# Eight more block multiplications of the first product by seven, behind an attention that is packed more tightly

**Profiler page.** How to read it: one execution, slowest core, us unless ns; L and a number is a source line. 1 busy time by engine, 2 the same in 40 slices (tenths; PEclk the granted TensorE clock), 3 DMA queues, 4 the chain that set the end, 5 groups by cost and what they waited for, 6 DMA issues and landing times.

```text
span 1565.5 us, 25376 instructions
## 1 busy us (share of the span) xinstructions
PE 1558.7 (100%) x9150; PEld 1544.1 (99%) x9150; DVE 1124.1 (72%) x1829; ACT 826.3 (53%) x1448; POOL 248.3 (16%) x356
## 2 busy tenths in 40 slices
PE   8999999999999999999999999999999999999999
PEld 7999999999999999999999999999999999999999
DVE  8766566666666877877879767667667986876874
ACT  6766568666667543443445654344356643443442
POOL 7746348635400000000000000000000000000000
PEclk9999999999999999999999999999999999999999
DMA  9366469466527445245245542442448645245231
GB/s 293 129 226 222 162 225 328 172 219 226 199 101 250 149 157 165 83 157 173 80 152 173 218 162 101 142 162 101 142 169 286 203 146 187 89 131 190 91 112 41
DMA packets 173950, 262.79 MB, mean 168 GB/s; under 512 B 16640, under 2 KB 153856, under 8 KB 173824
## 3 DMA queue, kind: packets, MB, share of 16 engines
q1 hardware_dynamic: 173824, 261.16, 49.7%
HBM read 154.14 MB, written 106.95 MB: 167 GB/s over the span
## 4 chain that ended last, share of the span: by engine, by line
PE 98%; DMA 1%; DVE 0%; SPq 0%; issue 0%; ACT 0%; POOL 0%; POOLq 0%
PE bank L918 45%; PE bank L786 25%; PE bank L941 22%; PE bank L740 2%; PE bank L753 1%; PE bank L778 1%; PE bank L777 1%; PE bank L776 1%; PE bank L775 1%; DMA wi_raw<-moe_w_in 0%; DMA v_raw<-v_rest 0%; PE bank L758 0%; PE bank L816 0%; SPq L363 0%; DVE wi_lo L1330 0%
## 5 line engine op out<-in xcount | busy, mean ns | idle before, releaser
L918 PE MATMUL bank<-gf,f_hi 128*128 128x384 f32 x2688 | 681.8, 334 | 0.0
L918 PEld LDWEIGHTS bank<-gf,f_hi 128*128 128x128 f32 x2688 | 484.9, 188 | 0.3 <-DVE u_b L1382 0.3
L918 PE MATMUL bank<-gf,f_lo 128*128 128x384 f32 x1344 | 448.9, 334 | 0.0
L1061 ACT ACTIVATE gf<-b 128x768 fp32r<-128x768 f32 x336 | 278.6, 845 | 262.0 <-PE bank L918 176.2
L1369 DVE TENSOR_TENSOR gf<-b,gf 128x768 fp32r<-128x768 f32 x336 | 314.1, 951 | 43.4 <-ACT gf L1061 43.4
L941 PE MATMUL bank<-xf,w_hi 128*128 128x384 f32 x1344 | 341.0, 334 | 0.0
L786 PE MATMUL bank<-x_hi,wi_hi 128*128 128x384 f32 x752 | 254.2, 338 | 1.1 <-DVE g_st L1450 1.1
L918 PEld LDWEIGHTS bank<-gf,f_lo 128*128 128x128 f32 x1344 | 252.3, 188 | 0.0
L786 PE MATMUL bank<-x_hi,wi_lo 128*128 128x384 f32 x752 | 251.5, 334 | 0.0
L786 PE MATMUL bank<-x_lo,wi_hi 128*128 128x384 f32 x752 | 251.4, 334 | 0.0
L941 PEld LDWEIGHTS bank<-xf,w_hi 128*128 128x128 f32 x1344 | 242.7, 188 | 0.3 <-DVE u L1544 0.3
(11 more groups left out here) (106 smaller groups left out, 1464.2 us busy)
## 6 DMA issues: line engine op xcount, KB each, us to landing
b<-g_dram SPq DMA_DIRECT2D x192, 384.0 KB, 4.1
g_dram<-g_st SPq DMA_DIRECT2D x192, 192.0 KB, 2.6
g_dram<-c_st SPq DMA_DIRECT2D x192, 192.0 KB, 1.9
s_dram<-su_s SPq DMA_DIRECT2D x24, 512.0 KB, 2.9
k_raw<-k SPq DMA_DIRECT2D x32, 288.0 KB, 3.8
q_sb<-q SPq DMA_DIRECT2D x48, 192.0 KB, 3.4
y_dram<-o_st SPq DMA_DIRECT2D x48, 192.0 KB, 1.9
x_raw<-y_dram SPq DMA_DIRECT2D x24, 384.0 KB, 5.1
```

The source lines that it names most:

```text
L918: last = mm(dst[:, 0:H], w[:, 2 * i + kt, cols], x[:, half, kt, :], start=q_ < 3 and i == 0 and kt == 0 and h == 0, stop=q_ >= 4 and i == ...
L1061: copy(gf[layer][r % GRING][:, 0], unit_source(n)[:, 2 * i:2 * i + 2, :], ACT.Copy).then_inc(gf_hi, 1)
```

**Timings so far.**

| what | before |
|---|---|
| time, median of 3 (lowest to highest) | 1567.22 us (1566.86 to 1567.84) |
| span of the profiled execution | 1565.5 us |
| TensorE busy | 1558.7 us (100%), 9150 matmuls |
| VectorE busy | 1124.1 us (72%) |
| ScalarE busy | 826.3 us (53%) |
| GpSimd busy | 248.3 us (16%) |

**Computes.**

```python
def _attn_ref(q, k, v):                      # q, k, v: (8, 8, 576, 64)
    k_p = k.reshape(B, H, Sp, 8, D).mean(axis=3)   # Sp = 72
    v_p = v.reshape(B, H, Sp, 8, D).mean(axis=3)
    scores = scale * np.matmul(q, k_p.transpose(0, 1, 3, 2))
    scores = scores - np.max(scores, axis=-1, keepdims=True)
    attn = np.exp(scores)
    attn = attn / (np.sum(attn, axis=-1, keepdims=True) + 1e-09)
    return np.matmul(attn, v_p)

def _moe_ref(x, w_in, w_out):                # x: (4608, 512), w_in: (512, 2048), w_out: (2048, 512)
    h = x @ w_in
    g = np.where(h >= 1, h, np.where(h <= -1, 0.0, (h + 1) ** 2 / 4))
    return g @ w_out

def _moe2_ref(x, w_in, w_out):
    r = np.maximum(x @ w_in, 0.0)
    return (r * r) @ w_out
```

**Modification.** The first product keeps 8 chunks in the plain form (128 slots) and makes the last 4 chunks, two supers of 8 tiles of hidden units, by the seven block products that the third product already used; both layers share that code. The attention has to be done within the 128 slots, so from pair 10 on two pairs are started every 5 slots. Its outputs for the last 16 pairs go to DRAM and come back as block operands. The subtraction of the greatest score moves from VectorE into the bias of six exponentials for each pair on ScalarE. The activation of the block products takes two ScalarE passes and one VectorE pass for each block. The low parts of the first forms of w_out move from GpSimd to VectorE, and the weight sums grow from 24 to 32 loads, the last 12 of them after the slots.

```diff
-    SLOTS = NC * NF
     SUPERS = NC // 2
+    PLAIN = 8
+    SLOTS = PLAIN * NF
+    APART = PLAIN * HP
     JPS = SUPERS * JP
     UNITS = 28
     ALL = SUPERS * UNITS
-    SUMS = 3 * JP
+    EARLY_SUMS, SUMS = 2 * JP + 4, 4 * JP
+    X_AT, X_AFTER = (0, 1, 2, 3, 0, 2, 3, 1), {4: 0, 5: 2, 6: 3, 7: 1}
+    SUMS_FROM, SUMS_EACH = 14, 5
+    BEGIN = (PLAIN // 2, 0)
+    N0 = [one * JP for one in BEGIN]
...
+        def turn(a):
+
+            return 19 + 5 * ((a - BY_TWOS) // 2)
+
         def pairs_at(g, step):
 
 
-
-
-            first = {4: 1, 5: 4, 6: 7, 7: 9}
-            by_twos = (-2, 1, 2, 6, 7, 9, 10), (-2, 4, 5, 6, 8, 9, 10)
-
-            scores_at = {5: 1}
-
-            def begin(a):
-                return first.get(a, 4 * (a - 5))
+            first = {4: 1, 5: 4, 6: 7, 7: 9, 8: 12, 9: 16}
+            alone = dict(scores=0, top=1, exp=1, normal=2, transposes=3, high=4, low=4, values=5, tokens=6)
+            even = dict(scores=0, top=1, exp=1, normal=2, transposes=5, high=6, low=6, values=8, tokens=9)
+            odd = dict(scores=0, top=1, exp=2, normal=3, transposes=5, high=6, low=7, values=8, tokens=9)
 
             def taken_at(a):
                 if a >= BY_TWOS:
-                    return begin(a - a % 2) + by_twos[a % 2][step] + (step == 0 and a < BY_TWOS + 2)
-                if step == 0:
-                    return begin(a) + scores_at.get(a, 0 if a <= 2 * HP else -1)
-                return begin(a + 1 if step > 4 and a % 2 == 0 else a) + step
-
-            return [a for a in range(HP, PAIRS) if taken_at(a) == g and (a > HP or step > 2)]
+                    return turn(a) + (odd if a % 2 else even)[step]
+                if step == "scores":
+                    return first[a] + {5: 1, 9: -1}.get(a, 0)
+                return first[a + 1 if step in ("values", "tokens") and a % 2 == 0 else a] + alone[step]
+
+            return [a for a in range(HP, PAIRS) if taken_at(a) == g
+                    and (a > HP or step not in ("scores", "top", "exp", "normal"))]
...
+        def due(a):
+
+            return turn(a) + 2 * (a % 2) if a >= BY_TWOS else 4 * a - 21
 
         def key_slot(m):
 
-            return 4 * need(m) - (25 if m < 8 else 29 if m % 2 else 27)
+            return due(need(m)) - (4 if m < 8 else 7 if m % 2 else 6)
...
+                u, r = divmod(g - SUMS_FROM, SUMS_EACH)
+                if r == 0 and 0 < u <= EARLY_SUMS:
+                    store_sum(u - 1)
+                if r == 0 and 0 <= u < EARLY_SUMS:
                     load_sum(u)
-                if 0 <= u < SUMS and r == 3:
-                    store_sum(u)
-                for f in range(4):
-                    if g == 76 + 4 * f:
-                        for i in range(4):
-                            load_form(0, f, i)
-                n = g - SLOTS + 22
-                if n == 0:
-                    sp.wait_ge(s_full, PAIRS)
-                    sp.wait_ge(k_pooled, KPAIRS)
-                    sp.wait_ge(v_pooled, KPAIRS)
-                    sp.wait_ge(su_out, 16 * SUMS)
-                if n == 8:
-                    sp.wait_ge(h_full, SLOTS - NF)
-                if 0 <= n < 12:
-                    load_b_part(0, ("11", "12", "22")[n // 4], n % 4)
-                elif 12 <= n < 20:
-                    f = n // 4 + 1
-                    sp.wait_ge(h_full, SLOTS - NF + 4 * (f - 3))
-                    load_form(0, f, n % 4)
-                elif 20 <= n < 22:
-                    sp.wait_ge(h_full, SLOTS - 4)
-                    load_form(0, 6, 2 * n - 40)
-                    load_form(0, 6, 2 * n - 39)
+                if g == SLOTS - 14:
+                    load_w(0, 0)
+                    load_x(0, BEGIN[0])
+                if g == SLOTS - 12:
+                    load_w(0, 1)
+                if g == SLOTS - 9:
+                    load_w(0, 2)
+                if g == SLOTS - 7:
+                    load_w(0, 3)
+                if g == SLOTS - 6:
+                    load_w(0, 4)
+                if g == SLOTS - 3:
+                    load_w(0, 6)
...
-            second_product(0)
-            for n in range(0, JPS, 2):
-                for i in range(7):
-                    for m in (n, n + 1):
-                        tile_ready(i, m)
-                        product(i, m)
-            second_product(1)
+                    pe.wait_ge(c22_made, quad(layer, n) + 1)
+
+            for layer in range(2):
+                for n in range(N0[layer], JPS, 2):
+                    for i in range(7):
+                        for m in (n, n + 1):
+                            tile_ready(layer, i, m)
+                            product(layer, i, m)
+                second_product(layer)
...
             def exps(a):
-                act.wait_ge(s_below, a + 1)
-                probs = prob[a % 2][:, :, :]
-                copy(probs, probs, ACT.Exp, scale=Dh ** -0.5 / POOL).then_inc(s_exp, 1)
+                act.wait_ge(s_top, a + 1)
+                if a >= 2:
+                    act.wait_ge(t_full, a - 1)
+                for n in range(2 * NT):
+                    t, h = divmod(n, 2)
+                    last = copy(prob[a % 2][:, t, h * G:(h + 1) * G], s_ps[a % 2][:, n * G:(n + 1) * G],
+                                ACT.Exp, bias=negmax[a % 2][:, n:n + 1])
+                last.then_inc(s_exp, 1)
...
+                if a >= APART:
+                    n = a - APART
+                    if n >= GST:
+                        act.wait_ge(x_out[n % GST], 16 * (n // GST))
+                    copy(x_st[n % GST][:, :], pv_bank(a), ACT.Copy).then_inc(x_staged, 1)
+                    return
...
+                for i, at_slot in enumerate((11, 10, 8, 8, 7, 6, 6)):
                     if g == SLOTS - at_slot:
-                        block_high(n)
-                for n, at_slot in enumerate((6, 5, 4, 3, 2, 2, 1, 1)):
+                        tokens2_high(0, BEGIN[0], i)
+                for p, at_slot in ((0, 9), (1, 5), (2, 3), (3, 1)):
                     if g == SLOTS - at_slot:
-                        form_high(0, 4 + n // 4, n % 4)
+                        w_high(0, p)
...
+            def z11(n):
+                z = c_st[n % 2][0]
+                act.wait_ge(product_done, product_count(0, n, 4))
+                c_free(0, n, 0)
+                copy(z[:, :], xa_ps[n % 2][:, 0:H], ACT.Relu, bias=half_sb[:, 0:1], scale=0.5).then_inc(z11_made, 1)
+                act.wait_ge(z11_made, n - N0[0] + 1)
+                copy(z[:, :], z[:, :], ACT.Square).then_inc(z11_ready, 1)
+
+            def z22(n):
+                z = u3[n % 2]
+                act.wait_ge(c22_made, quad(0, n) + 1)
+                copy(z[:, :], c_st[n % 2][3][:, :], ACT.Relu, bias=half_sb[:, 0:1], scale=0.5).then_inc(z22_made, 1)
+                act.wait_ge(z22_made, n - N0[0] + 1)
+                copy(z[:, :], z[:, :], ACT.Square).then_inc(z22_ready, 1)
+
+            def z21(n):
+                z = p1[n % 2]
+                act.wait_ge(c21_made, quad(0, n) + 1)
+                copy(z[:, :], c_st[n % 2][2][:, :], ACT.Relu, bias=half_sb[:, 0:1], scale=0.5).then_inc(z21_made, 1)
+                act.wait_ge(z21_made, n - N0[0] + 1)
+                copy(z[:, :], z[:, :], ACT.Square).then_inc(z21_ready, 1)
+
+            def z12(n):
+                z = u2[n % 2]
+                act.wait_ge(c12_made, quad(0, n) + 1)
+                copy(z[:, :], c_st[n % 2][1][:, :], ACT.Relu, bias=half_sb[:, 0:1], scale=0.5).then_inc(z12_made, 1)
+                act.wait_ge(z12_made, n - N0[0] + 1)
+                copy(z[:, :], z[:, :], ACT.Square).then_inc(z12_ready, 1)
...
-            def below(a):
+            def greatest(a):
 
                 src = s_ps[a % 2][:, 0:NT * KEYS].rearrange("p (n k) -> p n k", k=G)
                 dve.wait_ge(s_full, a + 1)
-                if a:
-                    dve.wait_ge(s_below, a)
-                vec.tensor_reduce(top[:, :], src, AX_X, ALU.max).then_inc(s_top, 1)
-                dve.wait_ge(s_top, a + 1)
                 if a >= 2:
-                    dve.wait_ge(t_full, a - 1)
-                vec.tensor_tensor(by_head(prob[a % 2][:, :, :]), src,
-                                  top[:, :].unsqueeze(2).broadcast_to([P, 2 * NT, G]), ALU.subtract)\
-                    .then_inc(s_below, 1)
+                    dve.wait_ge(s_exp, a - 1)
+                vec.tensor_reduce(negmax[a % 2][:, :], src, AX_X, ALU.max, negate=True).then_inc(s_top, 1)
...
+                tokens(0, BEGIN[0], {SLOTS - 11: ((0, 1),), SLOTS - 10: ((0, 2), (1, 0)), SLOTS - 9: ((1, 1), (0, 3)),
+                                     SLOTS - 8: ((0, 4), (1, 2)), SLOTS - 7: ((1, 3),), SLOTS - 6: ((1, 4),),
+                                     SLOTS - 5: ((1, 5), (1, 6))}.get(g, ()))
+                for p, at_slot in ((0, 7), (1, 4), (2, 2)):
                     if g == SLOTS - at_slot:
-                        block_low(n)
```

(131 more changed lines are left out.)

853 lines of the change are left out of this document (448 added, 405 removed).

**Effect.** Run time stayed within half a per cent, up by 0.46%.

| | before | changed |
|---|---|---|
| time, median (lowest to highest) | 1567.53 us (1566.86 to 1568.94) | 1575.01 us (1574.07 to 1575.69) |
| ratio, with its 95% interval | | 1.0046 [1.0031, 1.0060] |
| span of the profiled execution | 1565.5 us | 1572.7 us |

A forecast was written before the change was run, and what follows sets the result against it. TensorE was taken to bound the kernel, busy for 1558.7 of 1565.5 us. The terms 1567.2 - 16.6 + 1.5 + 6 + 1 gave 1559 us, range 1552 to 1566.

The forecast's parts named there:

- The saving: First product, two supers from 384 to 336 matmuls each: 96 matmuls go, at 0.173 us, 16.6 us saved.
- The packed attention: Attention's middle, two pairs in 5 slots instead of 8: VectorE and ScalarE 75 to 80% busy, waits 1 to 2 us.
- The block products of the first product: Its two supers: VectorE has 59 and about 61 us of work against TensorE's 58, so TensorE waits 6 us.
- The end of the slots: Last 11 slots before the block products: ScalarE full, 25 us of work in 23; 1 us lost at the seam.
- The second product: Stage after the block products: queue orders let a few microseconds slip into it; no separate term in the sum.
- The sum: Whole kernel: 16.6 us saved, 1.5, 6 and 1 us given back, from 1567.2 to 1559 us.
- The one sentence for the other side: VectorE and ScalarE idle 10 to 15% in 140 saturated us, attention misses slots: over 20 us lost, 1572; slower 0.10.
- its second condition: In the case for 1572 us: the attention misses its slots as well; no size of its own.

**Why the prediction was wrong.**

- The saving. Forecast: 96 matmuls at 0.173 us, 16.6 us. That was right. With the order in ScalarE's and VectorE's queues changed, the block products of the first product took 116.5 us, which is 672 matmuls at 0.1733 us, and with the queues reordered at the end of the slots and of the second product too, the kernel ran in 1559.6 us, with all of the change's work in it. That this is the forecast figure of 1559 is chance: the forecast held 8.5 us of losses for other reasons.
- The packed attention. Forecast: 1 to 2 us of waits at 75 to 80% busy engines. Right in its size, though VectorE was busy only 70% (ScalarE 77%): TensorE's matmuls stood 1.2 and 0.6 us apart at two places, 61 and 80 us, and nowhere else after the first 35 us wider than 0.4 us until the last slots, which makes 1.5 us above the normal 0.17.
- The block products of the first product. Forecast: VectorE full, 59 and 61 us of work for its two supers (pairs of token chunks) against TensorE's 58 each, hence 6 us lost. The reason was wrong and the size too small: 10.6 us were lost. VectorE was busy for 97 of 116 us. With its clips cut to 16 of 384 columns, 17 us less work, the stage was only 1.1 us shorter; with nothing removed and only ScalarE's and VectorE's preparatory pieces put elsewhere in their queues, all 10.6 us came back, with VectorE busy for 106.0 of 116.5 us. The main cause of the measured outcome is this order: pieces for later stages stood in front of the work that TensorE needed next. In ScalarE's queue the first of them stood idle for 4.8 us while its load was under way, and the activation behind started 4.7 us after its input was made. That ScalarE's queue counts here more than VectorE's is read from this timeline; the runs moved pieces in both. The reordering alone took the kernel from 1575.0 to 1564.2 us, past the kernel before (1567.9 in those runs). The failing step was to add up VectorE's busy time against 58 us and to read the sum as the danger; what should have been asked is what each queue has in front of the piece that TensorE needs next, and when that piece's input arrives.
- The end of the slots. Forecast: 1 us, with ScalarE full (25 us of work in 23). Measured: 3.0 us in four gaps, with ScalarE busy for 20.5 of the last 25 us. The term was mis-sized, and ScalarE wasn't full. Splitting two weight tiles some twelve slots earlier, and the tokens' operands one or two, took those gaps away and brought 1.2 us of smaller ones.
- The second product. Forecast: a few microseconds might slip into it, and nothing was put in the sum. Measured: 8.0 us, about half at its start, where VectorE works nearly without a pause, and half at its end. There the change had given the pieces for the third product new places: one token piece, at unit 150 (a unit is 12 matmuls) where it had been at 160, waited 5.6 us for TensorE at the head of ScalarE's queue, and a weight tile after it 3.6 us for its load. With these pieces 1 to 7 units later both waits were gone and the product was 2.8 us shorter. The prediction has no term for the end of that stage.
- The sum. Forecast losses 1.5 + 6 + 1 = 8.5 us, measured 4.6 + 10.6 + 8.0 = 23.2 us against 16.6 saved. The one sentence for the other side (over 20 us lost, 1572 us) came within 3 us of the outcome, by idle time between dependent steps, and slower had been given a chance of 0.10. It was right that the engines beside TensorE idle while it waits; its second condition, an attention that misses its slots, didn't come, so the nearness of its number is in part luck.
- Why the third product bears nearly the same order without a wait stays open. Its ScalarE has less to do, since there not all four outputs of a block take two passes of ScalarE and none takes a clip behind them. That makes 32 us of work in the 58 us from 892 us and 30 in the last super, against 43 in the first product's. But from the start of its first super, with the weight tiles at the same places, it is 40.2 us of 58, and TensorE lost nothing:

```profile
870.50:928.50 58.00, 58.00 (x337) 58.00 (x336) 43.57 (x66) 40.23 (x75) 0.00 (x0) 1.00 0.52 187
```

  The first super of the first product, which lost 2.5 us, has 43.4 us on ScalarE and 51.6 on VectorE. In the third product's last super ScalarE even waits 4.7 us for the load of a form piece, as long as in the first product's, and TensorE loses nothing. So the order costs nothing where there is slack behind it. How much slack is enough, and on which engine, the runs don't show; the cut of the squares, which gave back 5.1 us without touching the order, says only that it matters.

**What to carry to other kernels.**

When work that fits one stage is copied to a fuller one, price not only the engines' sums but the order of each in-order queue. Where little slack is left, nothing for a later stage should stand in front of a piece that the critical engine needs, and above all nothing whose load or space may not be there yet. Put such pieces where the engine has nothing due, one at a time, after their loads. If an engine at 75% busy holds up another, look at its timeline for the piece at the head and what it waited for before taking work away from anyone.

**What the runs showed of the hardware.**

- Moving 34 us of VectorE's work (17 in each of two layers) to GpSimd made the kernel 4.3 us slower. VectorE's instructions with two SBUF operands ran longer beside GpSimd (one of 128x768, 950 ns alone, took up to 3.1 us) while those with an operand in a bank did not (549 and 548 ns). The wait that opened the largest loss followed one such instruction.
- In the changed kernel TensorE's granted clock fell to half, the lower of its two levels (1.2 GHz), within 2 us after two matmuls had stood 1.9 us apart and while the next two stood 1.1 us apart:

```profile
455.00:465.00 10.00, 8.08 (x45) 7.43 (x44) 5.93 (x12) 6.84 (x13) 0.00 (x0) 0.99 0.81 259
465.00:475.00 10.00, 9.62 (x39) 9.62 (x40) 8.20 (x16) 6.70 (x14) 0.00 (x0) 0.67 0.47 159
```

  The mean of 0.67 over 10 us is about 6.7 us at half speed, some 3.3 us of matmul time. It isn't a loss of its own beside the 10.6 us but a part of them: with the clips cut short the clock stayed at full speed and the stage still took 126.0 us, because the waits were longer instead. Nor does a long gap alone bring the fall: at 835 us two matmuls stood 2.1 us apart, the widest distance after the start of the slots, and the clock stayed at full speed (1.00 from 820 to 870 us).
